# Router ahead of the weight splits, and one quarter of a weight's low half on GpSimd

**Profiler page.** The page is one execution under the profiler, slowest core; times in us unless marked ns, Lnnn a source line. Parts: engine busy times, 40 slices in busy tenths (PEclk is TensorE's granted clock), DMA queues, the critical chain, the costliest instruction groups (busy, mean ns, idle before and its releaser), DMA issues.

```text
span 753.0 us, 21855 instructions
## 1 busy us (share of the span) xinstructions
PE 696.6 (93%) x7980; PEld 512.9 (68%) x7981; DVE 504.1 (67%) x941; ACT 315.2 (42%) x547; POOL 161.4 (21%) x208
## 2 busy tenths in 40 slices
PE   6988897848799999999999999889999999999998
PEld 5665665737487677766777677577757776777665
DVE  8789888898777857576685778577476733333332
ACT  3666677861442513433341544523543542221221
POOL 2468676402211011201111110332122000000000
PEclk9799997859989999999999999999999999999999
DMA  9943200735856565637465564554232100000001
GB/s 211 243 99 102 44 29 30 253 127 156 213 153 195 173 203 160 202 92 254 113 179 183 170 192 146 190 173 96 57 84 67 32 15 2 29 28 28 23 20 43
DMA packets 105905, 90.48 MB, mean 120 GB/s; under 512 B 79616, under 2 KB 79616, under 8 KB 105856
## 3 DMA queue, kind: packets, MB, share of 16 engines
q1 hardware_dynamic: 57776, 59.51, 25.6%
q10 hardware_dynamic: 43888, 16.67, 9.7%
q0 software_dynamic: 4192, 13.64, 6.3%
HBM read 65.16 MB, written 15.47 MB: 107 GB/s over the span
## 4 chain that ended last, share of the span: by engine, by line
PE 60%; DVE 17%; issue 7%; ACT 6%; SPq 3%; DMA 2%; ACTq 2%; POOL 2%; DVEq 2%; POOLq 0%
PE SO_ps L876 5%; PE SO_ps L877 5%; PE SO_ps L878 5%; PE S_ps L876 4%; PE S_ps L878 4%; PE O_ps L893 4%; PE S_ps L877 4%; PE O_ps L892 4%; PE O_ps L891 4%; PE PT_ps L891 4%; PE PT_ps L893 4%; PE PT_ps L892 4%; DVE w_abs L1435 3%; SPq L447 2%; ACT w_ring L1062 2%
## 5 line engine op out<-in xcount | busy, mean ns | idle before, releaser
L876 PE MATMUL SO_ps<-xT,w_ring 128*128 128x128 f16 x832 | 143.2, 221 | 9.8 <-issue 4.8
L876 PE MATMUL S_ps<-xT,w_ring 128*128 128x128 f16 x832 | 140.8, 219 | 4.6 <-ACT xT L1162 1.3
L877 PE MATMUL SO_ps<-xT,w_ring 128*128 128x128 f16 x832 | 143.1, 221 | 0.0
L878 PE MATMUL SO_ps<-xT,w_ring 128*128 128x128 f16 x832 | 143.1, 221 | 0.0
L878 PE MATMUL S_ps<-xT,w_ring 128*128 128x128 f16 x832 | 140.8, 219 | 0.0
L877 PE MATMUL S_ps<-xT,w_ring 128*128 128x128 f16 x832 | 140.8, 219 | 0.0
L1062 ACT ACTIVATE w_ring<-stages,w_scale 128x1024 f32 (+1 forms) x80 | 85.7, 1137 | 82.3 <-DVE w_scale L1455 47.7
L1470 DVE SCALAR_TENSOR_TENSOR w_ring<-stages,w_scale,w_ring 128x1024 f32 (+1 forms) x80 | 97.7, 1280 | 26.3 <-ACT w_ring L1062 23.0
L876 PEld LDWEIGHTS SO_ps<-xT,w_ring 128*128 128x128 f16 x832 | 82.3, 99 | 15.6 <-issue 11.7
L876 PEld LDWEIGHTS S_ps<-xT,w_ring 128*128 128x128 f16 x832 | 81.4, 98 | 8.9 <-issue 5.4
L877 PEld LDWEIGHTS SO_ps<-xT,w_ring 128*128 128x128 f16 x832 | 82.3, 99 | 1.6
(11 more groups left out here) (343 smaller groups left out, 1217.3 us busy)
## 6 DMA issues: line engine op xcount, KB each, us to landing
stages<-in_moe_w SPq DMA_DIRECT2D x14, 2048.0 KB, 9.1
y_sorted<-y_sb ACTq DMA_DIRECT2D x28, 256.0 KB
stages<-in_moe_w SPq DMA_DIRECT2D x8, 512.0 KB, 3.5
stages<-in_moe_w_in SPq DMA_DIRECT2D x2, 2048.0 KB, 8.1
stages<-in_moe_w_out SPq DMA_DIRECT2D x2, 2048.0 KB, 9.1
x2T<-in_q SPq DMA_DIRECT2D x16, 192.0 KB, 3.3
x2T<-in_k SPq DMA_DIRECT2D x16, 192.0 KB, 3.8
stages<-in_v SPq DMA_DIRECT2D x16, 192.0 KB, 3.8
```

What stands on the lines that cost most here:

```text
L876: pe.matmul(h, w_hi_c, xT[parity][:, c, :], start=(c == 0), stop=False)
L877: pe.matmul(h, w_hi_c, xT[parity][:, DC + c, :], start=False, stop=False)
L878: last = pe.matmul(h, w1_v2[:, ring, 1, c, f * P:(f + 1) * P], xT[parity][:, c, :], start=False, stop=(c == DC - 1))
```

**Old kernel.**

| | us |
|---|---|
| median of 3 runs | 764.98 (755.46 to 767.33) |
| profiled execution, time / span | 754.76 / 753.0 |
| PE busy | 696.6 (93%) |
| VectorE (DVE) busy | 504.1 (67%) |
| ScalarE (ACT) busy | 315.2 (42%) |
| GpSimd (POOL) busy | 161.4 (21%) |
| load of expert 1's w1 issued at | 153.72 |
| first expert's tokens turned on PE from | 166.14 |
| first matmul of the first expert at | 168.46 |

**Reference program.**

```python
logits = x @ w_gate
noise_scale = np.log1p(np.exp(x @ w_noise))
noisy_logits = logits + noise_scale * noise
top2 = np.argpartition(-noisy_logits, 2, axis=1)[:, :2]
...
for e in range(E):
    ...
    h = np.maximum(x[mask] @ w1[e], 0.0)
    out[mask] += top2_w[mask, k, None] * (h @ w2[e])
```

**Change tried.** VectorE makes quarter 0 of the low half of w1 ahead of the logits (before: 0 and 1), and 1 and 2 behind them (before: 2 and 3). Quarter 3 is made by GpSimd in two operations: it scales the staged values in place, then subtracts the high half; the second signals that the low half is complete, after VectorE's part is done. ScalarE does all four sums of w2 behind the softplus (before: two ahead of it).

```diff
@@ gpsimd, behind the warm-up partition_all_reduce
+            quarter = parts(UN)[PARTS - 1]
+            pool.wait_ge(w_hi[0], PARTS)
+            pool.tensor_scalar(stage[0][:, quarter], stage[0][:, quarter], w_scale[:, 0:1], None, ALU.mult)\
+                .then_inc(first_scaled, 1)
+            pool.wait_ge(first_scaled, 1)
+            pool.wait_ge(first_lo, 1)
+            pool.tensor_tensor(w1_ring[:, 0, 1, quarter], stage[0][:, quarter], w1_ring[:, 0, 0, quarter], ALU.subtract)\
+                .then_inc(w_lo[0], 1)
             pool.wait_ge(xs_stored, 16 * NT)
             pool.wait_ge(warmed, 16)
             pool.wait_ge(first_ready, 1)
@@ scalar
             act.wait_ge(gated, NT)
-            for n in range(2):
-                sum_first(n)
             act.wait_ge(z_ready, 1)
             act.activation(r_b[:], r_a[:], ACT.Exp, scale=-1.0).then_inc(softplus_ready, 1)
             act.wait_ge(softplus_ready, 1)
             act.activation(r_a[:], r_b[:], ACT.Ln, bias=1.0).then_inc(softplus_ready, 1)
-            for n in range(2, PARTS):
+            for n in range(PARTS):
                 sum_first(n)
@@ vector, split_lo
                 if PARTS - 1 in some:
                     last.then_inc(w_lo[kind], 1)
+                elif PARTS - 2 in some and e == 0:
+                    last.then_inc(first_lo, 1)
@@ vector, router
-            split_lo(0, 0, 0, [0, 1])
+            split_lo(0, 0, 0, [0])
 
             z = logits[:, :, E:2 * E]
             dve.wait_ge(gated, NT)
             step(dve.tensor_scalar(logits[:], G_ps, one(G_UNSCALE), None, ALU.mult))
             dve.scalar_tensor_tensor(r_a[:], z, -1.0, z, ALU.mult, ALU.max).then_inc(z_ready, 1)
 
-            split_lo(0, 0, 0, [2, 3])
+            split_lo(0, 0, 0, [1, 2])
             dve.wait_ge(softplus_ready, 2)
```

More of the change, by code:

```diff
@@ L294, in build @@
         probs_hi, probs_lo = sem("probs_hi"), sem("probs_lo")
+        first_lo, first_scaled = sem("first_lo"), sem("first_scaled")
         probs_ready, probs_turned, masked = sem("probs_ready"), sem("probs_turned"), sem("masked")
```

**Effect.** The edit cost 1.6% of the run time.

The changed kernel took 771.33 us, median of 4 runs (760.23 to 779.18), against 760.73 us for the kernel before, whose runs were by then 4 (755.46 to 767.33). The ratio is 1.0158, with a 95% interval of 1.0106 to 1.021: slower, by about 12 us (8 to 16). Whether it is slower by more than 2% these runs leave open.

The account below looks back on a forecast made before the run. VectorE's chain of small operations was taken to bound the kernel up to the first gather, PE after it. The sum -1.0 + 1.2 = about 0 gave 764.0 us, range 754.5 to 768 us.

Parts of the forecast that it names:

- a gain of 1.0 us on VectorE: In the router: shorter VectorE and ScalarE paths into the softplus let it go on about 1.0 us earlier.
- a loss of 1.2 us at the first gather: At the first gather: expert 1's w1 load moves onto it, costing one to two us, entered as 1.2.
- GpSimd is free at 154.6 us and done with the quarter near 160 us: On GpSimd before the first gather: scaling about 2.9 us, subtraction 2.1 to 2.9 us, ending just before the gather's issue.
- The strongest way to the other side: At the first gather: it takes the full 8.8 us, driving the first expert about 4.5 us later, to 769 us.

Follow-up runs that it names:

- the order alone: The changed kernel without GpSimd's two operations, the fourth quarter given back to VectorE; 755.56 us against 756.69 us for the kernel before, ratio 0.9984.
- the tiny operation: The kernel before plus one 128x1 tensor_scalar on GpSimd behind the warm-up partition_all_reduce, and a memset of its tile; 760.66 us against 756.69 us, ratio 1.0074.
- PE kept busy: The whole change with 92 filling matmuls instead of 20 before the first gathered rows; 762.20 us against 754.72 us for the kernel before, ratio 1.0104.
- the quarter ahead: The whole change with GpSimd's quarter ahead of its warm-up indirect DMA and reduction, VectorE signalling completion; 764.14 us against 756.69 us for the kernel before, ratio 1.0173.
- the load held back: The whole change, with SyncE loading expert 1's w1 only after the first gather lands; 763.64 us against 754.72 us for the kernel before, ratio 1.0085.

**Why the prediction was wrong.**

The prediction was 764.0 us, no change, from a gain of 1.0 us on VectorE and a loss of 1.2 us at the first gather. Measured was a ratio of 1.0158 (1.0106 to 1.021), about 12 us slower.

**The main cause.** GpSimd's quarter stands behind a partition_all_reduce. Between the reduction and the tensor_scalar that scales the quarter GpSimd idled 7.03 us, waiting for no engine. The first gather stands behind the quarter in GpSimd's program, so it was issued 6.0 us after its row numbers were written, where 0.8 us were usual, and everything behind it moved. Three runs tie the loss to this order of operations and not to the work. With the reduction taken out and the quarter left on GpSimd the gap vanished, the next expert's rows were copied 0.8 us late instead of 11.2, and the kernel took 755.57 us against 756.69 us (ratio 1.0023, 0.9984 to 1.0061; some of this level is luck, see below). With the quarter given back to VectorE, and the rest of the change kept, the ratio was 0.9984 (0.9944 to 1.0025). And a multiplication of 128 numbers behind the reduction, in the kernel before, made a gap of 10.6 us and a ratio of 1.0074 (1.0037 to 1.0111). That the gap belongs to the change from one kind of operation to the other, and not to the work, is read from two things. It stood ahead of the smallest operation as ahead of the large one: 10.60 us for 128x1, 7.03 us for 128x1024. And the five kernels with arithmetic on GpSimd behind the warm-up reduction, or without that reduction, show a further gap of 6.09 to 6.45 us ahead of the next reduction, where the kernel before, the order alone and the quarter moved ahead show none. What GpSimd does in these gaps is not shown: the profile has no row there.

**Where the 11.0 us of the trace lie**, step by step from one mark ahead of the router, the end of VectorE's last copy of gate tokens (from there to the end of the span the trace shows 604.90 us before and 615.93 us after):

- The softplus and all that follows on VectorE came 1.0 us earlier, as forecast: the first row numbers were there 12.4 us behind the mark instead of 13.4. This term was right, and it was worth nothing: the gather didn't wait for it any more.
- The gather was issued 5.2 us later relative to its row numbers. The failed step is the sentence that GpSimd is free at 154.6 us and done with the quarter near 160 us. The work was sized well (2.85 + 2.12 us, forecast 2.9 and 2.1 to 2.9); the 7.0 us ahead of it were left out. They could have been suspected: the row of the reduction showed 6.14 us of idle time put down to "issue", at a place where GpSimd waited for nobody.
- The gather landed in 7.0 us instead of 3.5 us, because the load of the next w1, released by the same quarter, was issued in the same 0.1 us. Forecast was 1 to 2 us of loss, measured were 3.3 us. With the load held until the gather had landed it took 3.5 us, and the ratio was 1.0085 (1.005 to 1.0121).
- PE ran most of the first expert at a clock of 0.50, 3.6 us more. This term was missing in the sum. Before, the filling matmuls (products whose result nobody uses) ran until the gathered rows landed; now PE idled 8.5 us between them and the rows, and its clock fell from 0.92 to 0.50. With 92 of them instead of 20 the clock stayed at 1.00, the first expert took back these 3.6 us and the ratio was 1.0104 (1.0058 to 1.015).

These make -1.0 + 5.2 + 3.3 + 3.6 = 11.1 us of delay where the next expert's rows are copied, and 11.0 us at the end: with the whole change what is left gives nothing back.

**The price on VectorE was overlooked too**, though it didn't set this result. While GpSimd subtracted, a 0.26 us operation of VectorE took 2.19 us in the kernel without the reduction and 2.09 us in the one with the quarter moved ahead of the reduction, each ending about 0.1 us behind GpSimd's. In the first of them that alone ate the 1.0 us of gain, so even the undisturbed change had nothing to win. Both stretched operations read two inputs from SBUF. They are not the only ones that were stretched: in the changed kernel itself a CAST of 128x24 with one input took 1.64 us beside the subtraction (0.18 us before), behind the first row numbers, where it cost the gather nothing. What the two engines compete for is not shown.

**The strongest way to the other side was named, for half of its reason.** The prediction priced a gather of 8.8 us at 769 us. The 8.8 us are a misreading: they belong to one of the transposing transfers that ScalarE issues out of the gather buffer, and the slowest gather of the kernel before landed in 7.9 us. The gather did collide with the load, but later and behind a gap that the prediction didn't know of.

**Where luck had a part.** Some 54 us behind the mark PE idles for 4.25 us in the kernel before, and from 65 us on for 3.86 us in the changed one, and works at about half clock for a few microseconds after it (0.53 in the kernel before). Without the reduction, with the tiny operation and with PE kept busy this wait was at most 2.4 us and the clock stayed at 1.00, which gives some 3 us back. So the ends of these three traces show their kernels too good by about that much, and so do the ratios (1.0023, 1.0074, 1.0104) as far as the other executions are like the traces: ahead of this wait, at a transfer issued 49.4 us behind the mark in the kernel before, they were 2.7, 6.4 and 9.0 us late, and at the end 0.1, 3.5 and 5.5 us.

**What stays open.** The size of 12 us rests on four executions between 760.23 and 779.18 us, of which only the slowest has a trace; the fastest was 4.8 us above the fastest of the kernel before. The late gather and the slow first expert show in other traces too (gather 4.3 us late with the load held and 4.4 us with PE kept busy). Moving the quarter ahead of the reduction gave a ratio of 1.0173 (1.01 to 1.0246), some 13 us, where the medians differ by 7.5 us and the trace, of the fastest of four runs, shows 6.0 us; the rest is not explained. Why PE's later wait is shorter in three of the kernels was not followed. That a gap grows longer beside other transfers rests on two traces beside a load (9.53 and 10.60 us) and the rest without (5.9 to 7.2 us); no run was made for it alone. Nor was one made for what GpSimd does in a gap.

**What to carry to other kernels.**

On GpSimd, look at what stands before and behind an operation, not only at its cost: ordinary arithmetic between two partition_all_reduces cost two gaps of 6 to 7 us here (7.03 and 6.19 us), and what was queued behind it waited: the first gather was issued 6.0 us after its row numbers instead of 0.8. Work given to an engine that is idle isn't free if that engine is also the one that issues the transfer the others wait for. A filler that keeps PE at its clock is sized to the wait it bridges; when a change lengthens the wait, the filler must grow with it, or the delay is paid a second time in clock (here 3.6 us, taken back by 92 filling matmuls instead of 20).

**What the runs showed of the hardware that was not expected.**

- The gap between a partition_all_reduce and a tensor_scalar on GpSimd: 7.03, 6.95 and 7.19 us with no load under way, 10.60 us beside a load of 2 MB. Ahead of a reduction: 5.9 to 6.5 us, and 9.53 us beside that load. A tensor_copy and an indirect DMA between two reductions brought no gap in the kernel before.
- PE's clock fell after short idle times as well: after 1.56 us idle ahead of the gathered rows (the quarter ahead) most of the first expert ran at 0.50, and so it did after 2.93 us (the tiny operation) and 5.60 us (the load held back); with 0.46 us (PE kept busy), or none, it ran at 1.00 (each time with some 1.3 us more behind the turning, for the copy).
- A VectorE operation with two inputs in SBUF was held for about 1.9 us beside one tensor_tensor of GpSimd (2.19 and 2.09 us instead of 0.26). So were operations with one input: an integer tensor_scalar of 128x24, 0.18 us before, took 2.01 us with the load held and 2.00 us with PE kept busy, each ending within 0.05 us of the subtraction.
- A gather of 128 token rows landed in 7.0 us when a load of 2 MB was issued in the same 0.1 us, and in 3.5 us without it.
